# Turning the gathered tokens of an expert by tiles of 128 tokens instead of by slices of 128 features

### Which function is being tuned?

```python
def _moe_ref(x, w_gate, w1, w2):
    ...
    for idx in order:                      # logits, largest first
        tok, e = (int(idx) // E, int(idx) % E)
        if assigned[tok] >= 0 or counts[e] >= cap:
            continue
        assigned[tok] = e
        counts[e] += 1
        ...
    for e in range(E):
        mask = assigned == e
        h = np.maximum(x[mask] @ w1[e], 0.0)
        out[mask] = h @ w2[e]
    return out

x = attention(q, k, v, mem_k, mem_v)
x = _moe_ref(x, ...)
return _moe2_ref(x, ...)                   # top 2 of 8, noisy gates
```

### What was edited?

Before, a turn took one slice of 128 features for all three groups of 128 tokens: three transposes, 384 columns, four turns for each expert. It waited until all three gathers had landed. After, a turn takes one group of 128 tokens for all four slices of features: four transposes, 512 columns, three turns for each expert. Each gather has a semaphore of its own, and a turn waits for its own alone. The copy and the subtraction cover 128x512 and write four pieces of 128 columns each. In the steps with a search the turns stood after count 5, vote 5, count 6 and vote 6; now they stand after vote 5, count 6 and vote 6, and DVE subtracts before `met` of round 6, after it, and after `chosen`. In the seventh and eighth steps the fourth turn goes, and in the seventh a piece of `combine` comes after each of the three.

```diff
--- before.py
+++ after.py
@@ -259,7 +259,7 @@
         tokens_ready = sem("tokens_ready")
-        gathered = sem("gathered")
+        gathered = [sem(f"gathered{t}") for t in range(TPE)]
         xg_turned = sem("xg_turned")
@@ -374,11 +374,11 @@
 
-                    pool.wait_ge(xg_turned, e * KT)
+                    pool.wait_ge(xg_turned, e * TPE)
                 for c in range(e * TPE, (e + 1) * TPE):
                     pool.indirect_dma_start(out=xg[:, c % TPE, :], out_offset=None, in_=x_dram[:, :],
                                             in_offset=bass.IndirectOffsetOnAxis(ap=token_of[:, c:c + 1], axis=0),
-                                            bounds_check=N - 1, oob_is_err=False).then_inc(gathered, 16)
+                                            bounds_check=N - 1, oob_is_err=False).then_inc(gathered[c % TPE], 16)
                 for c in range(e * TPE, (e + 1) * TPE):
@@ -532,8 +532,11 @@
 
-        def xg_bank(e, kt):
-            return bank[kt % 2] if isinstance(e, int) and e == E - 2 else bank[0]
+        def xg_bank(e, t):
+            return bank[t % 2] if isinstance(e, int) and e == E - 2 else bank[0]
+
+        def xg_tile(part, t):
+            return xgT[part][:, :, t * P:(t + 1) * P]
@@ -718,23 +721,23 @@
                 pe.wait_ge(met_up, n * len(SHIFTS) + s + 1)
                 nc.tensor.matmul(votes_ps, digit_unit[0:bins, s, :], met[0:bins, :], start=True, stop=True).then_inc(votes_up, 1)
 
-            def turn_xg(e, kt):
-                pe.wait_ge(gathered, 16 * TPE * (e + 1))
-                if isinstance(e, int) and e == E - 2 and kt:
-                    pe.wait_ge(xg_lo, e * KT + kt - 1)
-                    if kt == 1:
+            def turn_xg(e, t):
+                pe.wait_ge(gathered[t], 16 * (e + 1))
+                if isinstance(e, int) and e == E - 2 and t:
+                    pe.wait_ge(xg_lo, e * TPE + t - 1)
+                    if t == 1:
                         pe.wait_ge(yT_copied, (e - 1) * TPE + 2)
-                elif not (isinstance(e, int) and e == 0 and kt == 0):
-                    pe.wait_ge(xg_lo, e * KT + kt)
-                for t in range(TPE):
-                    last = nc.tensor.transpose(xg_bank(e, kt)[:, t * P:(t + 1) * P], xg[:, t, kt * P:(kt + 1) * P], ident[:])
+                elif not (isinstance(e, int) and e == 0 and t == 0):
+                    pe.wait_ge(xg_lo, e * TPE + t)
+                for kt in range(KT):
+                    last = nc.tensor.transpose(xg_bank(e, t)[:, kt * P:(kt + 1) * P], xg[:, t, kt * P:(kt + 1) * P], ident[:])
                 last.then_inc(xg_turned, 1)
 
             def turn_y(e, t):
                 if not (isinstance(e, int) and e == 0 and t == 0):
                     pe.wait_ge(yT_copied, e * TPE + t)
                 if isinstance(e, int) and e == E - 3 and t == 2:
-                    pe.wait_ge(xg_lo, (E - 1) * KT)
+                    pe.wait_ge(xg_lo, (E - 2) * TPE + 2)
                 pe.wait_ge(y_done, e * TPE + t + 1)
                 for kt in range(KT):
                     last = nc.tensor.transpose(bank[1][:, kt * P:(kt + 1) * P], y_sb[:, t, kt * P:(kt + 1) * P], ident[:])
@@ -754,7 +757,7 @@
                 if f == 0:
-                    pe.wait_ge(xg_lo, (e + 1) * KT)
+                    pe.wait_ge(xg_lo, (e + 1) * TPE)
                 if not (first and f < 2):
@@ -805,8 +808,8 @@
                 done = 0
                 for s in range(len(SHIFTS)):
                     count(n, s)
-                    if k is not None and s >= 5:
-                        turn_xg(k, 2 * (s - 5))
+                    if k is not None and s == 6:
+                        turn_xg(k, 1)
                     if j is not None:
                         if s == 0:
                             hidden(j, FT - 2)
@@ -818,7 +821,7 @@
                         if s == 2:
                             sum_tokens(k, bank[6][:, 0:2 * TPE])
                         if s >= 5:
-                            turn_xg(k, 2 * (s - 5) + 1)
+                            turn_xg(k, 2 * (s - 5))
                     if j is not None:
                         if s == 0:
                             hidden(j, FT - 1)
@@ -877,10 +880,9 @@
                 combine(j, 18, 20)
                 gate_y(j, 1, k)
                 combine(j, 20, 21)
-                for kt in range(3):
-                    turn_xg(k, kt)
-                    combine(j, 21 + kt, 22 + kt)
-                turn_xg(k, 3)
+                for t in range(TPE):
+                    turn_xg(k, t)
+                    combine(j, 21 + t, 22 + t)
                 hidden(k, 0)
                 turn_y(j, 2)
                 hidden(k, 1)
...
@@ -1216,9 +1217,10 @@
 
-            def xg_low(e, kt):
-                dve.wait_ge(xg_hi, e * KT + kt + 1)
-                V.tensor_tensor(xgT[1][:, kt, :], xg_bank(e, kt)[:, 0:CAP], xgT[0][:, kt, :].bitcast(F32), ALU.subtract).then_inc(xg_lo, 1)
+            def xg_low(e, t):
+                dve.wait_ge(xg_hi, e * TPE + t + 1)
+                V.tensor_tensor(xg_tile(1, t), xg_bank(e, t)[:].rearrange("p (k s) -> p k s", k=KT),
+                                xg_tile(0, t).bitcast(F32), ALU.subtract).then_inc(xg_lo, 1)
@@ -1373,7 +1375,7 @@
                         if s == 3:
                             taken_tokens(k, bank[6][:, 0:2 * TPE])
                         if s == 6:
-                            xg_low(k, 1)
+                            xg_low(k, 0)
                         if s >= 3:
                             w_low(k, s - 3, 1)
                     dve.wait_ge(counts_up, n * len(SHIFTS) + s + 1)
@@ -1385,8 +1387,8 @@
                             dve.wait_ge(taken_ranks, k + 1)
                             taken_places(k, bank[6])
                             taken_tiles(k)
-                        if s >= 5:
-                            xg_low(k, 2 * (s - 5))
+                        if s == 6:
+                            xg_low(k, 1)
                     if j is not None and s == 1:
                         s1_low(j, 7)
                         w_low(j, CH + 3, 1)
@@ -1409,7 +1411,7 @@
                 link(V.tensor_tensor(chosen[:, :, 0:E], proposal[:], over_experts(colt[0][:]), ALU.mult))
                 V.tensor_tensor(chosen[:, :, E:2 * E], proposal[:], over_experts(colt[1][:]), ALU.mult).then_inc(chosen_up, 1)
                 if k is not None:
-                    xg_low(k, 3)
+                    xg_low(k, 2)
                     w_low(k, CH, 1)
 
                 dve.wait_ge(tally_up, n + 1)
@@ -1481,8 +1483,8 @@
                 taken_places(k + 1, bank[7])
                 w_low(k, 2, 1)
                 w_low(k, 3, 1)
-                for kt in range(KT):
-                    xg_low(k, kt)
+                for t in range(TPE):
+                    xg_low(k, t)
                 taken_tiles(k + 1)
                 taken_rows(k + 1, 0)
                 s1_low(k, 0)
...
@@ -1748,9 +1749,9 @@
             copy_logits(NT - 1)
 
 
-            def xg_high(e, kt):
-                act.wait_ge(xg_turned, e * KT + kt + 1)
-                nc.scalar.copy(xgT[0][:, kt, :], xg_bank(e, kt)[:, 0:CAP]).then_inc(xg_hi, 1)
+            def xg_high(e, t):
+                act.wait_ge(xg_turned, e * TPE + t + 1)
+                nc.scalar.copy(xg_tile(0, t), xg_bank(e, t)[:].rearrange("p (k s) -> p k s", k=KT)).then_inc(xg_hi, 1)
 
             def s1_high(e, f):
                 act.wait_ge(s1_ready, e * FT + f + 1)
@@ -1808,15 +1809,14 @@
                     copy_gate(j, 0)
                 if k is not None:
                     xg_high(k, 0)
-                    xg_high(k, 1)
                 if j is not None:
                     copy_yT(j, 1)
                 if k is not None:
-                    xg_high(k, 2)
+                    xg_high(k, 1)
                 if j is not None:
                     copy_gate(j, 1)
                 if k is not None:
-                    xg_high(k, 3)
+                    xg_high(k, 2)
                     w_high(k, CH, 1)
                 if j is not None:
                     copy_y(j, 2)
...
```

### Where does the old version spend its time?

The page is one execution under the profiler, slowest core; times in us unless marked ns, Lnnn a source line. Parts: engine busy times, 40 slices in busy tenths (PEclk is TensorE's granted clock), DMA queues, the critical chain, the costliest instruction groups (busy, mean ns, idle before and its releaser), DMA issues.

```text
span 1331.2 us, 27839 instructions
## 1 busy us (share of the span) xinstructions
PE 1235.2 (93%) x9680; PEld 1098.5 (83%) x9680; DVE 915.5 (69%) x1826; ACT 574.6 (43%) x1232; POOL 285.4 (21%) x346
## 2 busy tenths in 40 slices
PE   6999982399999999999999999999999999999997
PEld 6888872287787887888898998999999899999986
DVE  4777766897877877764697666666666666666662
ACT  4666650133332333434424444545544444554441
POOL 4000000202202012030114242323324232332422
PEclk9999995599999999999999999999999999999998
DMA  8887744433332442454306134232343523234210
GB/s 144 168 167 166 166 107 171 145 132 98 113 119 63 136 132 72 142 159 151 94 30 209 56 92 139 62 113 96 123 135 99 167 69 113 97 121 140 87 42 13
DMA packets 174298, 154.65 MB, mean 116 GB/s; under 512 B 105117, under 2 KB 137885, under 8 KB 174240
## 3 DMA queue, kind: packets, MB, share of 16 engines
q1 hardware_dynamic: 151552, 102.83, 27.7%
q0 software_dynamic: 16128, 44.56, 11.0%
q10 hardware_dynamic: 6560, 6.49, 1.4%
HBM read 206.13 MB, written 33.75 MB: 180 GB/s over the span
## 4 chain that ended last, share of the span: by engine, by line
PE 37%; issue 37%; DVE 10%; POOL 9%; DMA 4%; ACT 2%; POOLq 1%; DVEq 0%; SPq 0%; ACTq 0%
PE bank L766 7%; PE bank L786 7%; DMA out<-result,token_now 3%; PE bank L642 3%; POOL partial L421 3%; POOL out L431 3%; PE bank L651 2%; PE bank L630 2%; POOL held L401 2%; PE bank L1000 2%; PE bank L666 2%; POOL x L405 2%; PE bank L712 2%; PE bank L1027 2%; PE bank L730 2%
## 5 line engine op out<-in xcount | busy, mean ns | idle before, releaser
L569 DVE TENSOR_TENSOR w_part<-w_sb,w_part 128x1024 fp32r<-128x1024 f32 x280 | 341.7, 1224 | 100.1 <-ACT w_part L563 92.2
L563 ACT CAST w_part<-w_sb 128x1024 fp32r<-128x1024 f32 x280 | 290.6, 1046 | 209.0 <-PE bank L1027 153.9
L1000 PEld LDWEIGHTS bank<-x2T,w_part 128*128 128x128 f32 x2688 | 326.3, 192 | 4.4 <-DVE x2T L1557 1.4
L1000 PE MATMUL bank<-x2T,w_part 128*128 128x256 f32 x2688 | 327.9, 283 | 1.6 <-DVE x2T L1557 1.1
L1027 PE MATMUL bank<-w_part,h2T 128*128 128x512 f32 x1344 | 312.6, 391 | 0.0
L1027 PEld LDWEIGHTS bank<-w_part,h2T 128*128 128x128 f32 x1344 | 250.1, 188 | 51.0
L786 PE MATMUL bank<-w_part,hT 128*128 128x512 f32 x576 | 159.6, 415 | 3.7 <-DVE w_part L569 3.7
L766 PE MATMUL bank<-xgT,w_part 128*128 128x384 f32 x768 | 146.2, 343 | 1.2 <-DVE xgT L1221 1.2
L1915 ACT ACTIVATE h2T<-bank 128x512 fp32r<-128x512 f32 x112 | 66.9, 598 | 176.4 <-PE bank L1000 154.9
L379 POOL DMA_INDIRECT xg<-x_dram,token_of x24 | 29.5, 1231 | 521.7 <-DVE token_of L1256 281.2
L766 PEld LDWEIGHTS bank<-xgT,w_part 128*128 128x128 f32 x768 | 133.5, 190 | 2.8 <-DVE xgT L1221 1.4
(11 more groups left out here) (281 smaller groups left out, 1310.9 us busy)
## 6 DMA issues: line engine op xcount, KB each, us to landing
w_sb<-in_moe_w SPq DMA_DIRECT2D x280, 512.0 KB
k_in<-in_k SPq DMA_DIRECT2D x32, 240.0 KB
v_in<-in_v SPq DMA_DIRECT2D x32, 240.0 KB
q_in<-in_q SPq DMA_DIRECT2D x32, 192.0 KB
x_dram<-x_sb SPq DMA_DIRECT2D x32, 192.0 KB, 3.0
out<-zeros SPq DMA_DIRECT2D x1, 6144.0 KB, 19.7
y_dram<-y_sb ACTq DMA_DIRECT2D x24, 256.0 KB, 2.0
x<-y_dram,slot_now POOLq DMA_INDIRECT x56
```

The source lines that it names most:

```text
L563: scalar.copy(split_part(0, c), raw_part(c)).then_inc(hi_ready[c], 1)
L569: nc.vector.tensor_tensor(split_part(1, c), raw_part(c), split_part(0, c).bitcast(F32), ALU.subtract).then_inc(lo_ready[c], 1)
L1000: last = nc.tensor.matmul(bank[2 + g % 2][:, at:at + TILE], w1_part[a][:, kt, f * P:(f + 1) * P], x2T[b][:, kt, :], start=(f % 2 == 0 and ...
```

### How fast was the old version?

| | before |
|---|---|
| median of 3 runs | 1335.63 us (1335.44 to 1335.97) |
| profiled execution, its own time | 1333.03 us |
| its span in the profile | 1331.2 us |
| mean granted TensorE clock | 0.963 |
| PE busy | 1235.2 us (93%) |
| DVE busy | 915.5 us (69%) |
| ACT busy | 574.6 us (43%) |
| POOL busy | 285.4 us (21%) |
| turns of `xg`, line L730 | 96 transposes of 128x128, 260.1 to 613.2 us |
| high copies, L1753 | 32 of 128x384, median 480 ns |
| low subtractions, L1221 | 32 of 128x384, median 558 ns |

### Faster or slower?

New time over old: 0.9954, so close to no change.

| | before | after |
|---|---|---|
| median | 1334.97 us (6 runs, 1333.07 to 1335.97) | 1329.72 us (6 runs, 1327.07 to 1330.01) |
| ratio | | 0.9954 (95% interval 0.9944 to 0.9964) |
| profiled execution, its own time | 1333.03 us | 1327.07 us |
| its span | 1331.2 us | 1325.2 us |
| mean granted clock | 0.963 | 0.966 |

The kernel is 5.25 us faster by the medians, 6.0 us by the two profiled spans. The forecast was 11.5 us.

What follows compares the result with a forecast made beforehand. PE was taken to bound the first mixture's steps, the search alone the step that first turns tokens. Gains of 6 (idle), 4 (clock) and 1.5 us (first step) sum to 11.5 us, giving 1324 us, range 1319 to 1331.

Steps and rivals of the forecast that it cites:

- the two waits that it counted on: First-mixture steps, round 5: vote 0.77 us late, second turn waiting 0.79 us for the first's subtraction; both should go.
- the turn ahead of the vote: Search round 5: the vote starts 0.77 us late; moving the turn from between count 5 and vote 5 should remove that.
- The idle term of the sum: PE's idle time around the first two turns, five first-mixture steps: 7.8 us in all, 6 us counted as gain.
- The clock term: Granted clock falling behind PE's idle times in the first mixture: costs 5.5 us; if idleness causes it, 4 us returns.
- The term of the first step: Step that first turns tokens, paced by the search: third-gather wait and subtraction in the chain; 1.5 us counted as gain.
- The slower side: Longer subtractions before the last comparison and hidden layer delay PE 1 us more in five steps, clock falling: about 1339 us.

### Why the kernel gained, and why only half of the forecast

**The main cause.** The change gains because the second turn of the gathered rows no longer waits for the subtraction of the first: in five steps that wait was 4.0 us together, and after the change it is gone. The old kernel with only this wait taken away, by a second PSUM bank for the second turn, took 1329.26 us (1328.72 to 1329.92), 5.5 us less than before. That this is also the time of the whole change, 1329.72 us (1327.07 to 1330.01), hides two effects that cancel. With the first turn alone put back ahead of the vote of round 5, where it stood in the old kernel, the changed kernel took 1325.02 us (1322.81 to 1326.46). So the rest of the change (three turns instead of four, with a copy and a subtraction fewer for each expert, the second turn behind count 6, a semaphore for each gather) is worth another 4.2 us, and moving the first turn behind the vote gives back 4.7. Step 2, whose clock is full in all of them, shows the same order: 52.72 us before, 52.36 without the wait, 51.88 with the rest as well, 52.28 with the first turn moved. No run separates the parts of the 4.2 us; up to 0.9 us of it can be waits of another turn that the borrowed bank brought in.

**What was right.** The forecast said that TensorE limits the steps of the first mixture, that the second turn's wait would go, and that idle time of TensorE goes with the clock's falls. It named 1324 us with a range from 1319 to 1331 us, and 1329.72 us lies in it, near the slow end. The forecast gain was 11.5 us and the measured one 5.25 us. One of the two waits that it counted on grew instead, so that the time lies in the range owes something to the range's width. It also said that TensorE's matmuls stand back to back except around the first two turns. The trace shows three more waits in these steps, for `tied` (4.1 us), for the weights' low half (3.7 us) and for `above` (2.9 us); the change left them as they were, so the sum does not suffer.

**The step that failed: the turn ahead of the vote.** The forecast said that the vote of round 5 starts 0.77 us late because a turn stands between it and its count, so that it would start on time once the turn is moved. The wait grew instead, from 3.8 to 5.7 us in five steps (0.77 to 1.13 us in one). With that one turn put back between count and vote the kernel took 1325.02 us, 4.7 us less than with it moved: the comparison `met`, which the vote waits for, came at the same time with and without it (31.18 and 31.15 us into the step), so the turn had been filling a wait that exists without it. This half of the new order costs time.

**What the vote does wait for.** The last of three small gathers of the noise, which GpSimd issues at that time. In the five steps that matter, VectorE does not get the word that the count is done until 0.8 to 1.0 us after that gather's issue has ended. In the kernel after, the count ends at 361.34 us, the last noise gather is issued from 361.20 to 362.20, and `met` starts at 363.17. With the gate's matmuls moved away from ahead of the count, the count ended at 362.95, the last issue at 364.53 and `met` started at 365.42. From the count the delay is 1.83 and 2.47 us; from the end of the last issue it is 0.97 and 0.89 us. With the noise gathers issued after the second turn, `met` started 0.03 us after its count, and the kernel took 1321.35 us; with only the third gather delayed it took 1319.29 us. The old kernel with its noise gathers delayed took 1324.99 us, with the turn still ahead of the vote. So in these steps GpSimd's queue sets the time of this vote in either order.

The profile hinted at it, and the forecast did not read it. In the kernel before, step n = 3:

```profile
362.00 0.76 PE L712 MATMUL bank<-proposal,above 128*32 128x8 bf16 x24
362.63 1.00 POOL L383 DMA_INDIRECT noise_g<-in_moe_noise,token_of  x1 [0.30 <-issue]
362.69 0.55 PE L730 MATMUL bank<-ident,xg 128*128 128x128 f32 x3
...
364.50 0.15 DVE L1381 TENSOR_TENSOR met<-bank,room 32x8 bf16<-32x8 f32 x1 [1.91 <-remote]
364.55 0.48 ACT L1753 CAST xgT<-bank 128x384 fp32r<-128x384 f32 x1 [1.62 <-PE bank L730]
```

DVE was idle for 1.91 us ahead of `met`, released by "remote", and ScalarE's copy of the first turn started within 0.05 us of `met`, though the turn's own record ends at 363.24, 1.3 us earlier. The times of the semaphore updates, which the trace keeps, say on whose side it is: TensorE's three updates, for the count (ended 362.76), the first turn (363.24) and the three matmuls behind it (363.94), are recorded together at 364.47, 364.52 and 364.57 us, while ScalarE's update for a copy that ended at 362.93 is recorded at 362.94. So it is TensorE's word that comes late, for whoever waits. The forecast took the 0.77 us of the bracket and gave it to the nearest instruction that the change moves.

**The idle term of the sum.** The forecast counted 6 of 7.8 us. Measured, the waits fell from 7.8 to 5.7 us, by 2.1. The step in which the clock is full in both kernels is 0.44 us shorter, and five times that is 2.2 us. The two agree, though the second holds the fewer turns as well.

**The clock term.** The forecast counted 4 us of 5.5. In the loop before, the granted clock had fallen in all four steps, a mix of 2.4 and 1.2 GHz behind the idle times; in the profile after, it fell in two. Within the kernel after, a step at full clock took 52.48 us and one with a fall 53.99 or 54.08, so a fall costs 1.5 to 1.6 us there, and two fewer are worth an estimated 3.1 us by that. By the two steps that lost their fall it is less: they are 1.59 and 1.86 us shorter, of which 0.44 us each is the idle term, so that 2.6 us is left. In other kernels a step with a fall was 0.9 us longer (second bank) or 2.9 us (gate's matmuls moved). In the loop the falls go with idle time of TensorE at the vote: the clock fell in none of the four steps where the wait at the vote was away (three kernels), in one of four with 0.79 us there, in two of four with 0.85 or 1.13 us, in three of four with 1.80 us, and in all four with 0.77 us and 0.79 us one after the other. That idle time alone does not bring a fall: in step 2, just ahead of the loop, the waits were alike (0.76 and 0.88 us before, 1.74 us with the gate's matmuls moved), and the clock stayed full there in every kernel. The Trainium skill, in "TensorE: Matmul & The Clock Gate", section "Part 1: The HAM clock gate", says that the array's clock is reduced by default and that activity releases it. The trace agrees as far as it shows that: in the step before tokens are first turned (201.34 to 234.15 us), with TensorE busy for 8.10 us, the granted clock was 0.50, and in step 2, with 48.82 of 52.72 us busy, it was 1.00. A fall is not certain at a given wait, and this may be part of the spread: the kernel after ran between 1327.07 and 1330.01 us, the one with the third gather delayed between 1319.16 and 1319.91 us.

**The term of the first step.** The forecast counted 1.5 us for the step in which the search alone sets the pace. Its chain was indeed shorter by 0.98 us at `tied` (38.59 to 37.61 us into the step), but half of that was given back before the end of the step, which is 0.47 us shorter (46.57 to 46.10). That is the term's size at fault: 1.5 us counted, 0.5 measured.

**The slower side.** It was to come from longer subtractions that delay TensorE. A subtraction of 128x512 took 0.69 us, against 0.75 estimated, and no wait on them is left in the loop.

**What stays open.** How the issue of a gather holds TensorE's word of a count was not settled. The gathers' transfers still run when their issue has ended: in the kernel after, their last packets start at 363.11 us, 0.91 us after the end of the last issue. The Trainium skill, "Perfetto Trace Analysis", section "DMA Instruction — SWDGE (GPSIMD)", says that the profiler's end of such an instruction is the end of descriptor generation and not of the data's movement; this fits a hold that outlasts the issue by 0.77 to 0.99 us, but no run tells whether the transfer, its completion or something else is what holds. The Trainium skill, "Trainium Architecture — The Big Picture", section "What this means for kernel authors", says that of the engines only VectorE and GpSimd contend for a port to SBUF, under an exclusive lock. By that rule alone ScalarE would not be late, and here it was, by its start at 364.55 us. Nor does every gather hold the word. The gathers of xg, which are issued by the same engine just ahead, held nothing that shows: in the kernel after, `met` of round 4 started at 357.34 us, 0.07 us after its count, while one was being issued from 357.27 us. The first ones of the noise did not either: in the step that first turns tokens, where `met` of round 5 fell between the first and the last of them, it started 25.55 us into the step, and 25.57 with all three moved away; and where the three were issued behind the second turn, VectorE's `delta` started 0.04 us after its vote, at 368.92 us, with the second gather being issued from 368.69. All holds seen follow the last one of the noise's row; no run says why.

### What carries over to other kernels?

Before a wait is given to the instruction that stands ahead of it, look at when everybody else who waits on that engine is released: two engines let go at one moment, long after the record says the work was done, can point to a third party. A wait in a loop is then best tested by moving the third party alone; here a wait that delays one 4 kB gather was worth 10.4 us on top of the change by the medians (1329.72 to 1319.29 us; 8.5 us by the two ratios, 0.9954 and 0.989), more than the change itself gained. An instruction that stands inside a wait which it does not cause is free there, so moving it out costs time (0.40 us in step 2, for a turn of 0.66 us). And a variant that takes as long as the whole change does not show that the rest of the change is worth nothing: here the rest gained 4.2 us and lost 4.7.

### What did the runs show of the hardware that was not expected?

- The last of three small indirect gathers issued by GpSimd (128 rows of 32 bytes, 1.0 us each) delayed the semaphore updates of TensorE, and with them the release of VectorE and of ScalarE: in step n = 3 `met` started 0.89, 0.97, 0.99, 0.96 and 0.87 us after that gather's issue ended, in five kernels in which the count had ended by the record 2.47, 1.83, 1.85, 1.82 and 1.74 us before (gate's matmuls moved, after, turn put back, second bank, before). With two gathers and the third moved it was 0.77 us after the second, and with none near 0.03 us after the count.
- In the loop a fall of the granted clock made a step of some 52 us 1.5 to 1.6 us longer in the kernel after, 0.9 us with the second bank and 2.9 us with the gate's matmuls moved. The falls went with idle times of TensorE of 0.77 to 1.80 us at the vote, in some steps and not in others, and never in step 2.
